# Top-32 attention, an ELU layer and routed experts on one core: dividing the probabilities on GpSimd instead of multiplying the attention output by turned reciprocals

## The edit

The row sum and its reciprocal are now made for each tile (four buffers each) rather than for each group. GpSimd multiplies the 128x576 probabilities by the reciprocal in place, after the mask of its slot, and TensorE's turn of a tile waits for that. The widened tile, its turn on TensorE, its copy on ScalarE, VectorE's multiplication and the float32 tile `x_f` are gone. ScalarE rounds the product straight from PSUM into `x_h` and VectorE subtracts it from PSUM into `x_l`, both once per group; GpSimd's split is gone. VectorE's reciprocal moves within the slot from before `eight(old, 0, 2)` to behind `threshold(old)`, one slot earlier than before. On TensorE the first half of the scores is computed ahead of the slot's `prep`, and `prep(u + 1, 2)` ahead of `weigh`; ScalarE's evacuations change places in the same way.

```diff
-        rowsum = sbuf(ctx, "rowsum", [P, 2, 2])
-        rowrec = sbuf(ctx, "rowrec", [P, 2, 2])
-        rec_b = sbuf(ctx, "rec_b", [P, P])
+        rowsum = sbuf(ctx, "rowsum", [P, 4])
+        rowrec = sbuf(ctx, "rowrec", [P, 4])
...
-        x_f = sbuf(first, "x_f", [P, NB[1]])
-        rec_t = sbuf(first, "rec_t", [P, P])
...
-        rec_wide, rec_turned, rec_evac = sem("rec_wide"), sem("rec_turned"), sem("rec_evac")
-        xn_done, xh_done, xl_done = sem("xn_done"), sem("xh_done"), sem("xl_done")
+        weighted, xh_done, xl_done = sem("weighted"), sem("xh_done"), sem("xl_done")
...
+        def x_columns(G):
+            u, g_ = place(G, GPU)
+            b, blk, j = unit(u)
+            return j * NB[blk] + g_ * P, P if g_ < 2 else TAIL
+
...
         @block.gpsimd
         def _(pool):
-            def split_x(u):
-                b, blk, j = unit(u)
-                n = NB[blk]
-                wait(pool, xh_done, u + 1)
-                pool.tensor_tensor(x_l[blk][:, j * n:(j + 1) * n], x_f[:, 0:n], x_h[blk][:, j * n:(j + 1) * n].bitcast(F32),
-                                   ALU.subtract).then_inc(xl_done, 1)
-            def total(G):
-                sums_ = rowsum[:, G % 2, 0:2 if whole(G) else 1]
-                wait(pool, exp_done, last_of(G) + 1)
-                pool.tensor_scalar(sums_, sums_, 1e-9, 1.0, ALU.add, ALU.mult).then_inc(sum_done, 1)
-            def widen(G):
-                wait(pool, rec_done, G + 1)
-                wait(pool, rec_turned, G)
-                if whole(G):
-                    pool.tensor_copy(rec_b[:, :].rearrange("p (a d) -> p a d", a=2),
-                                     rowrec[:, G % 2, :].unsqueeze(2).to_broadcast([P, 2, D])).then_inc(rec_wide, 1)
-                else:
-                    pool.tensor_copy(rec_b[:, :], rowrec[:, G % 2, 0:1].to_broadcast([P, P])).then_inc(rec_wide, 1)
+            def total(T):
+                sum_ = rowsum[:, T % 4:T % 4 + 1]
+                wait(pool, exp_done, T + 1)
+                pool.tensor_scalar(sum_, sum_, 1e-9, 1.0, ALU.add, ALU.mult).then_inc(sum_done, 1)
+            def divide(T):
+                pr = probs[:, T % 3, 0:S]
+                wait(pool, rec_done, T + 1)
+                pool.tensor_scalar(pr, pr, rowrec[:, T % 4:T % 4 + 1], 1.0, ALU.mult, ALU.mult).then_inc(weighted, 1)
             def both_halves(T):
...
                 if s + 1 < NT:
                     both_halves(s + 1)
                     smaller(s + 1)
-                if 0 <= s - 3 < NT and ends_group(s - 3):
-                    total(group_of(s - 3))
+                if 0 <= s - 3 < NT:
+                    total(s - 3)
                 if 0 <= s - 2 < NT:
                     mask(s - 2)
-                if 0 <= s - 4 < NT and ends_group(s - 4):
-                    widen(group_of(s - 4))
-                if whole_in(s) is not None:
-                    split_x(whole_in(s))
+                if 0 <= s - 3 < NT:
+                    divide(s - 3)
                 for c, i in pieces_in(s):
                     split_w_in(c, i)
...
             def turn(T):
-                wait(pe, exp_done, T + 1)
+                wait(pe, weighted, T + 1)
                 wait(pe, pt_evac, T)
                 for c in range(FULL):
                     pe.transpose(tp[:, c * P:(c + 1) * P], probs[:, T % 3, c * P:(c + 1) * P], ident[:, :])
                 last = pe.transpose(tp[0:LAST_ROWS, FULL * P:NCH * P], probs[:, T % 3, S - LAST_ROWS:S], ident[:, :])
                 last.then_inc(tr_done, 1)
-            def turn_rec(G):
-                wait(pe, rec_wide, G + 1)
-                pe.transpose(pv_ps[:, P:2 * P], rec_b[:, :], ident[:, :]).then_inc(rec_turned, 1)
             def weigh(G):
...
                 if g_ == 0:
                     wait(pe, v_in[j], 64 * (b + 1))
                 wait(pe, pt_evac, T + 1)
-                wait(pe, xn_done, G)
+                wait(pe, xl_done, G)
                 n = P if g_ < 2 else TAIL
                 for c in range(NCH):
                     for hh in range(2):
...
                         if i == 0:
                             wait(pe, win_ls, 8 * KD)
-                            wait(pe, xl_done, 2 * NPAIR * mb + NPAIR * (blk + 1))
+                            wait(pe, xl_done, ahead(NPAIR * (2 * mb + blk + 1), GPU))
                         k_ = 0
                         for c in range(KD):
                             for wp, xp in ((win_h, x_h), (win_h, x_l), (win_l, x_h)):
...
             for s in range(END):
                 u, t = place(s, TPU)
                 nxt = unit(u + 1)[1] if u + 1 < NU else None
-                if 0 <= s - 5 < NT and ends_group(s - 5):
-                    turn_rec(group_of(s - 5))
+                G = scored_in(s)
+                if G is not None:
+                    score(G, 0)
                 if nxt == 0 and t in (0, 1):
                     prep(u + 1, t)
                 if nxt == 1 and t in (1, 3):
                     prep(u + 1, t // 2)
-                G = scored_in(s)
-                if G is not None:
-                    score(G, 0)
                 for step in mlp_steps(s, 0):
                     mlp(*step)
                 back = s - 4
...
                     score(G, 1)
                 for step in mlp_steps(s, 1):
                     mlp(*step)
+                if nxt == 0 and t == 1:
+                    prep(u + 1, 2)
                 if 0 <= back < NT and ends_group(back):
                     weigh(group_of(back))
-                if nxt == 0 and t == 1:
-                    prep(u + 1, 2)
             def last_turn(c):
                 pe.wait_ge(mlp_free[c % 2], LAST_DOWN[c])
                 for i, (off, n) in enumerate(ROWS[1]):
...
             def expo(T):
-                G = group_of(T)
                 wait(act, negated, T + 1)
                 wait(act, mask_done, T + 1)
-                wait(act, rec_done, G - 1)
+                wait(act, rec_done, T - 3)
                 act.activation(probs[:, T % 3, 0:S], probs[:, T % 3, 0:S], ACT.Exp,
                                bias=negmax[:, T % 3:T % 3 + 1], scale=SCALE,
-                               accum_out=rowsum[:, G % 2, head_of(T):head_of(T) + 1]).then_inc(exp_done, 1)
+                               accum_out=rowsum[:, T % 4:T % 4 + 1]).then_inc(exp_done, 1)
             def turned(T):
...
                 wait(act, pv_done, group_of(T - 3) + 1 if T >= 3 else 0)
                 act.copy(probs_t[:, T % 3, :], tp[:, 0:NCH * P]).then_inc(pt_evac, 1)
-            def turned_rec(G):
-                wait(act, rec_turned, G + 1)
-                wait(act, xn_done, G)
-                act.copy(rec_t[:, :], pv_ps[:, P:2 * P]).then_inc(rec_evac, 1)
-            def x_high(u):
-                b, blk, j = unit(u)
-                n = NB[blk]
-                wait(act, xn_done, ahead(u, GPU) + GPU[blk])
-                if b:
+            def x_high(G):
+                wait(act, pv_done, G + 1)
+                b, blk, j = unit(place(G, GPU)[0])
+                if b and j == 0 and place(G, GPU)[1] == 0:
                     for par in range(2):
                         wait(act, mlp_done[par], uses(b - 1, par, LAST_HIDDEN[blk][par], len(MLP_POSITIONS)))
-                act.copy(x_h[blk][:, j * n:(j + 1) * n], x_f[:, 0:n]).then_inc(xh_done, 1)
+                at, n = x_columns(G)
+                act.copy(x_h[blk][:, at:at + n], pv_ps[:, 0:n]).then_inc(xh_done, 1)
             ROWS_AT = FC * NB[1] - len(ROWS[1]) * DM
...
             for s in range(END):
                 u, t = place(s, TPU)
                 nxt = unit(u + 1)[1] if u + 1 < NU else None
+                G = scored_in(s)
+                if G is not None:
+                    score_evac(G, 0)
                 if nxt == 0 and t in (0, 1):
                     prep(u + 1, t)
                 if nxt == 1 and t in (1, 3):
                     prep(u + 1, t // 2)
-                G = scored_in(s)
-                if G is not None:
-                    score_evac(G, 0)
                 if 0 <= s - 3 < NT:
                     expo(s - 3)
                 if 0 <= s - 1 < NT:
                     bias(s - 1)
                 if 0 <= s - 5 < NT and ends_group(s - 5):
-                    turned_rec(group_of(s - 5))
+                    x_high(group_of(s - 5))
                 if 0 <= s - 2 < NT:
                     drop(s - 2)
-                if whole_in(s) is not None:
-                    x_high(whole_in(s))
                 for step in mlp_steps(s, 0):
                     mlp(*step)
                 back = s - 4
...
                 chain.until(("threshold", T))
                 dve.tensor_scalar(thr[:, T % 2, 1:2], thr[:, T % 2, 0:1], BIG, None, ALU.mult).then_inc(thr_done, 1)
-            def heads_in(G):
-                return slice(0, 2 if whole(G) else 1)
-            def reciprocal(G):
-                wait(dve, sum_done, G + 1)
```

(32 more changed lines are left out.)

## What the kernel has to compute

```python
# q, k, v: 4 x 8 x 576 x 64, float32
scores = scale * np.matmul(q, k.transpose(0, 1, 3, 2))
kth = np.partition(scores, -32, axis=-1)[..., -32:-31]
scores = np.where(scores >= kth, scores, -1e9)
attn = np.exp(scores - np.max(scores, axis=-1, keepdims=True))
attn = attn / (np.sum(attn, axis=-1, keepdims=True) + 1e-09)
x = np.matmul(attn, v)               # heads side by side: 2304 x 512
h = x @ w_in                         # 512 x 2048
g = np.where(h > 0, h, np.exp(np.minimum(h, 0)) - 1)
x2 = g @ w_out                       # 2048 x 512
# then: each of the 2304 rows goes to the best of 8 experts (512 -> 1024 -> 512, relu)
# and is weighted with its softmax gate
```

## Where the time went without the edit

| | |
|---|---|
| measured time, median of 3 runs | 1204.97 us (1201.8 to 1205.46) |
| profiled execution, span | 1204.3 us |
| TensorE (PE) busy | 1126.2 us, 94% of the span |
| VectorE (DVE) busy | 908.6 us, 75% |
| ScalarE (ACT) busy | 743.5 us, 62% |
| GpSimd (POOL) busy | 559.6 us, 46% |
| chain that ended last | PE 83%, ACT 6%, DVE 5%, issue 4%, POOL 1% |

### Its profile

How to read it: one execution, slowest core, us unless ns; L and a number is a source line. 1 busy time by engine, 2 the same in 40 slices (tenths; PEclk the granted TensorE clock), 3 DMA queues, 4 the chain that set the end, 5 groups by cost and what they waited for, 6 DMA issues and landing times.

```text
span 1204.3 us, 25076 instructions
## 1 busy us (share of the span) xinstructions
PE 1126.2 (94%) x7783; PEld 884.7 (73%) x7783; DVE 908.6 (75%) x3261; ACT 743.5 (62%) x1865; POOL 559.6 (46%) x768
## 2 busy tenths in 40 slices
PE   4676799999999999999999999999999999999997
PEld 1444577787678778767778866778877888888886
DVE  5989999879988978998997899894157565536351
ACT  5667686677678667767856776774453454536341
POOL 4888766546655555566555566563000111121211
PEclk9867799999999999999999999999999999999999
DMA  8210011110001111000112000000061166235401
GB/s 271 71 42 12 7 26 26 32 42 7 7 22 32 26 41 33 7 7 22 32 28 52 20 7 7 29 2 1 19 252 58 61 240 235 100 122 202 157 30 41
DMA packets 80362, 73.08 MB, mean 61 GB/s; under 512 B 60454, under 2 KB 60454, under 8 KB 79728
## 3 DMA queue, kind: packets, MB, share of 16 engines
q1 hardware_dynamic: 74064, 56.11, 14.9%
q0 software_dynamic: 3520, 10.75, 2.6%
q10 hardware_dynamic: 2656, 4.74, 1.1%
HBM read 62.14 MB, written 10.22 MB: 60 GB/s over the span
## 4 chain that ended last, share of the span: by engine, by line
PE 83%; ACT 6%; DVE 5%; issue 4%; POOL 1%; DMA 0%; SPq 0%; ACTq 0%; DVEq 0%; POOLq 0%
PE mlp L728 22%; PE mlp L719 15%; PE pv_ps L697 7%; PE sc L663 6%; PE tp L672 4%; PE tp L866 4%; PE sc L839 3%; PE tp L867 3%; PE tp L870 3%; PE sc L840 3%; PE sc L848 3%; DVE top L1244 2%; PE prep_ps L636 2%; PE mlp L823 2%; PE pv_ps L679 1%
## 5 line engine op out<-in xcount | busy, mean ns | idle before, releaser
L728 PE MATMUL mlp<-g,wout 128*128 128x320 f32 (+1 forms) x1024 | 278.6, 414 | 0.8 <-issue 0.5
L545 POOL TENSOR_TENSOR probs<-scores,probs 128x576 f32<-128x576 f32 x144 | 203.9, 1416 | 160.8 <-ACT probs L976 160.2
L1244 DVE MAX8 top<-larger_of 128x8 f32<-128x288 f32 x576 | 246.2, 448 | 3.6 <-ACT negmax L983 1.7
L728 PEld LDWEIGHTS mlp<-g,wout 128*128 128x128 f32 x1024 | 186.5, 192 | 67.4 <-issue 26.8
L1253 DVE MATCH_REPLACE8 larger_of<-top,larger_of 128x288 f32<-128x288 f32 x432 | 189.1, 443 | 0.0
L719 PE MATMUL mlp<-x_h,win_h 128*128 128x256 f32 (+1 forms) x512 | 162.8, 318 | 11.9 <-DVE g L1353 6.8
L719 PE MATMUL mlp<-x_h,win_l 128*128 128x256 f32 (+1 forms) x512 | 151.3, 295 | 0.0
L719 PE MATMUL mlp<-x_l,win_h 128*128 128x256 f32 (+1 forms) x512 | 151.1, 295 | 0.0
L969 ACT COPY scores<-sc 128x288 f32<-128x288 f32 x288 | 102.9, 405 | 76.9 <-PE sc L663 63.0
L1244 DVE MAX8 top<-smaller_of 128x8 f32<-128x288 f32 x288 | 131.7, 457 | 0.0
L503 POOL TENSOR_TENSOR smaller_of<-scores 128x288 int32<-128x288 int32 x144 | 115.0, 798 | 28.3 <-ACT scores L969 17.3
(11 more groups left out here) (233 smaller groups left out, 2171.3 us busy)
## 6 DMA issues: line engine op xcount, KB each, us to landing
w_exp<-in_moe_w SPq DMA_DIRECT2D x16, 2048.0 KB, 13.5
raw_q<-in_q SPq DMA_DIRECT2D x64, 64.0 KB, 2.1
raw_k<-in_k SPq DMA_DIRECT2D x32, 128.0 KB, 2.3
vals<-in_v SPq DMA_DIRECT2D x32, 128.0 KB, 2.4
g<-in_moe_w_in SPq DMA_DIRECT2D x4, 1024.0 KB, 5.1
wout<-in_moe_w_out SPq DMA_DIRECT2D x1, 4096.0 KB, 13.9
x_rows<-g ACTq DMA_DIRECT2D x12, 256.0 KB, 2.0
x_rows<-g ACTq DMA_DIRECT2D x8, 192.0 KB, 2.1
```

Source lines behind the costliest of these rows:

```text
L545: pool.tensor_tensor(pr, scores[:, T % NSC, :], pr, ALU.subtract).then_inc(mask_done, 1)
L728: mm = pe.matmul(mlp_ps[bank_][:, 0:NB[blk]], wout[:, c, i * P:(i + 1) * P], g[:, c * NB[blk]:(c + 1) * NB[blk]], start=(c == 0), stop=(c ...
L1244: ins = dve.max(ranks(T, half, 8 * r, 8 * r + 8), folds(T, half))
```

## Forecast, written ahead of the run

TensorE was taken to set the pace from 150 us on, VectorE before. About 13 us saved on turns minus 3 us lost in the first 150 us gave 10 us saved: 1195 us, range 1182 to 1212.

## On the chip

The edit saved 1.2% of the run time.

The changed kernel takes 1189.03 us (median of 4 runs, 1187.78 to 1190.98), the kernel before 1204.65 us (median of 4). The ratio is 0.9875, with a 95% interval of 0.986 to 0.989: 1.25% faster, about 15 us. The profiled execution spans 1186.0 us.

The account below looks back on a forecast made before the run.

Parts of the forecast that it names:

- The turn on TensorE: Where TensorE sets the pace, about 66 of 80 removed turns save say 0.2 us each: about 13 us off the path.
- The work off the path: ScalarE's 80 copies and GpSimd's widening and splits go; they were said to lie off the path, with no saving counted.
- The division on GpSimd: GpSimd's added 128x576 multiplication per tile, estimated at 0.7 us, at most 1.4; the turn's wait for it should stay hidden.
- The first 150 us: Before the ELU layer runs, VectorE sets the pace without slack; the change was to cost perhaps 3 us there.
- the two reasons given: For the first 150 us: VectorE's reciprocal can wait for a late exponential, and GpSimd, also splitting weights, gets fuller.
- The way to the other side: Exponential-to-turn path inside one slot holds VectorE or TensorE up 0.14 us or more in 144 slots: 1215 us.

## Looking back

### Why the prediction was right in direction and had only half of the cause

**What made the kernel faster.** Two things, both in the stage in which TensorE sets the pace: TensorE's 80 turns of the reciprocals are gone, and ScalarE no longer waits in the middle of a slot for VectorE. This stage is the 122 tiles from tile 22 to 144, beside which the ELU layer runs, and 15.9 us of the 18.3 between the two profiled executions lie in it. With the turns alone put back into the changed kernel it takes 1198.7 us instead of 1189.0; with the wait alone put back, and no work with it, 1195.5 us. TensorE's time in that stage shows the two apart (us):

```
                                stage    TensorE busy   TensorE idle
before                          698.5    682.9          15.6
changed                         682.6    672.3          10.3
changed, turns put back         691.6    682.5           9.1
changed, bare wait put back     689.6    673.0          16.6
```

The turns are busy time and the wait is idle time, and the change removed 10.6 us of the one and about 5 us of the other. The idle time comes mostly through VectorE's `g`, the activation of the ELU layer, for which TensorE waits. From 145 to 840 us, before, changed, and with the bare wait put back (total us, times, longest):

```profile
PE mlp L719 <- DVE g L1353: 6.8, 6, 1.6
```

```profile
PE mlp L689 <- DVE g L1303: 0.8, 2, 0.5
```

```profile
PE mlp L689 <- DVE g L1305: 5.4, 6, 1.3
```

**The two don't simply add up.** The differences of the two kernels, 9.7 and 6.5 us, make 16.2 us by the medians and 14.1 by the ratios, and the gain is 15.6 and 15.1; that they agree doesn't mean that each has a fixed price. In one period of the schedule (the 36 tiles from 94 to 130, 5.01 us faster after the change) the turn costs 3.19 us in the changed kernel, but only 1.56 us came of leaving it and ScalarE's copy of it out of the old one. What is left of the change beside the turn is worth 1.82 us with the turns there and 3.45 us without them. The bare wait costs 2.17 us in that period. So each part pays more once the other is gone, and how the gain divides between them depends on which goes first. Both put back in one kernel was not tried.

**The forecast of the time** was 1195 us, from 10 us saved; measured were 1189.03 us and about 15 us. The direction was right. That the size came as near as it did is in part luck: a turn term that was too large made up for some of a wait that was counted as nothing.

**The turn on TensorE** was taken as 0.2 us each, 66 times, 13 us. Put back into the changed kernel it costs 8.4 to 9.7 us, 9.0 of them in that stage; taken out of the old kernel, with ScalarE's copy of it, it gives 8.5 us, 5.3 of them in that stage. The 0.33 us that the turn lasts are a duration; the next instruction moves by less, 0.16 us where one preparation or another follows (1.41 us from the product to the preparation with the turn, 1.25 without). And not all of that arrives in the time: with the turns out of the old kernel 7.2 us come back in front of other instructions of TensorE. This term was sized too large by a third or more.

**The work off the path.** The prediction said that what ScalarE and GpSimd lose (the copies, the widening, the split) lies off the path, and counted nothing for it. Here it failed, by about 6 us: that is what the bare wait costs when it is put back (5.7 by the ratios, 6.5 by the medians). It looked at the work that went and not at the wait that went with it. The old kernel rounded x for a whole unit on ScalarE in the same slot in which VectorE, as its last operation, made it. The chain of waits of the kernel before shows what follows from this around one such slot (start us, us, engine, tile, line):

```profile
380.79 0.26 issue
381.06 0.14 DVE thr L1271
381.19 0.12 DVE x_f L1291
381.33 0.24 DVE x_f L1292
381.59 0.46 ACT x_h L1016
382.05 0.29 ACT g L1037
382.37 0.43 ACT g L1039
382.81 0.43 DVE g L1353
383.25 0.14 issue
383.38 0.71 PE mlp L719 x4
```

ScalarE's rounding (L1016) starts when VectorE's x_f is done. The activations of the ELU layer (L1037, L1039) stand behind it in program order, VectorE's g (L1353) needs them, and TensorE needs the bank that g sets free. The timeline has the two waits that belong to it:

```profile
381.59 0.46 ACT L1016 CAST x_h<-x_f 128x320 fp32r<-128x320 f32 x1 [2.26 <-DVE x_f L1292]
...
383.38 0.35 PE L719 MATMUL mlp<-x_h,win_h 128*128 128x256 f32 x1 [1.35 <-DVE g L1353]
```

2.26 us of ScalarE's idle time, on an engine that is busy for only 62% of the span, became 1.35 us of TensorE's. The change turns the dependence around: ScalarE rounds from PSUM, for which it waits only for TensorE, and VectorE subtracts at its slot's end. No wait of TensorE from 145 to 840 us is for that subtraction. In the changed kernel the waits in front of the rounding are

```profile
ACT x_h L977 <- PE pv_ps L667: 5.4, 7, 1.8
```

and none is for VectorE. The wait could have been read before: ScalarE's line for it stood among the waits of the kernel before, with 19.5 us in 13 times.

Two more kernels show that the wait can't just be moved, and that there was more to the old handling than this wait. With the rounding moved to the end of the slot in the old kernel TensorE's waits for `g` fell from 6.8 to 0.8 us, but GpSimd's subtraction then waited for the rounding, TensorE waited 4.2 us for the subtraction, and the kernel took 1205.1 us against 1204.3. With the old handling put back whole into the changed kernel, the wait and the subtraction on GpSimd and a copy on VectorE, it took 1204.8 us: that undoes the gain by itself. The 9 us that it costs beyond the bare wait were not taken apart.

**The new order** of scores and preparation, of which the prediction said nothing, is worth about 3 us (1192.4 us with the old order back), nearly all of it ahead of the ELU layer. This is apart from the two causes above: with the old order the later tiles took 681.9 us against 682.6, and one period of them 203.4 us against 202.9.

**The division on GpSimd** was taken as 0.7 us and hidden where TensorE sets the pace. Both held: it takes 749 ns, and with it left out those tiles took the same time (682.6 us). The working was less good. It had the product ready 1.2 us after the threshold, or 1.9 at worst, and 1.6 to 2.3 us ahead of the turn. In the place looked at the product ended 2.8 us after the start of the reciprocal, which stands right behind the threshold, because GpSimd's mask of 1.41 us stands ahead of it in the slot, and 1.25 us ahead of the turn.

**The first 150 us** were taken to lose 3 us, since VectorE has no slack there and GpSimd gets fuller. Measured against the kernel before, tile 1 to 22 takes 1.2 us more, but of larger parts: the division costs 6.9 us there (103.2 us without it), and the rest of the change saves 5.7 us of that again. Of these, 2.7 us match what turn and copy cost (106.2 us instead of 108.9 with them out of the old kernel) and 1.8 us the new order; the remaining 1.2 us are open, and single executions differ by about as much. Of the two reasons given, the late reciprocal is not it: moved later in VectorE's slot, it changed nothing (1189.7 us). GpSimd was busy for 84.67 of 90 us between 40 and 130 us, and TensorE stood idle for 25.6 us in front of its turns waiting for the product, nearly all there; in about every second of these tiles the turn started 0.05 us after the product's end. Whether GpSimd's load or the product's latency costs is not told apart.

**The way to the other side**, a path over four engines that holds TensorE or VectorE up by 0.14 us in every slot, came about only ahead of tile 22, where the division costs 6.9 us. Behind it the product was ready 0.75 us or more before its turn in every tile of the changed kernel, 2.5 us in the median.

### What to carry to other kernels

Removing an operation from an engine that isn't the bottleneck can still pay when the operation waits, in the middle of that engine's program order, for the end of another engine's slot: look at what stands behind such a wait and whether the bottleneck needs it. To price it, put a bare wait back and nothing else. An instruction on the bottleneck engine is worth at most the distance by which its successor moves, not its own duration, and part of that can come back as another wait. And where two causes lie in one change, leave each out of the kernel before as well as putting each back into the kernel after: here the turn's price differed by a factor of two between these.

### What the runs showed of the hardware

A single 128x128 turn has a duration of 0.33 us on TensorE, but moved the next instruction by only 0.08 to 0.26 us: 0.08 in front of the ELU layer's first matmuls (`x_h`), 0.16 where another turn or the layer's second half follows, 0.26 in front of the eight small matmuls of the scores (medians of the two kernels with the turn against the same places without it). The Trainium skill, TensorE: Matmul & The Clock Gate, Part 4, gives about 390 ns for a 128x128 turn of bf16 in isolation and about 275 ns in one kernel's context. This trace has 270 to 273 ns for turns in a row and 328 ns for a single one, and none of these is the price.

TensorE's granted clock fell to half its full speed, 1.2 GHz, for a short stretch inside the busy stage of several executions, the changed kernel's among them:

```profile
238.80:242.60 3.80, 3.80 (x26) 2.71 (x21) 0.55 (x4) 2.04 (x7) 0.19 (x1) 0.55 0.51 116
```

Just before it TensorE had been idle for 1.02 us in front of a preparation (waiting for ScalarE). That alone does not decide it: with the turn put back TensorE had the same idle time of 1.02 us in the same place, and the clock stayed at its upper level, 2.4 GHz. In the fall the matmuls of 320 columns start 0.27 us apart instead of 0.15, and the 8 tiles around it took 50.9 us instead of the 49.4 that the same 8 took a period later: 1.5 us. So single executions that differ by 1 to 3 us say little by their totals; a period in which neither has such a fall says more.
